# Padded value tiles, later first weights, and attention's stores on ScalarE's queue

**Trace summary.** One profiled execution on the slowest core, in us unless ns is written; L12 is line 12 of the kernel. 1 busy time (PEld: TensorE's weight loads), 2 busy tenths in 40 slices (PEclk: granted clock), 3 DMA queues, 4 the chain that ended last, 5 costly groups with the idle time before them and its releaser, 6 DMA issues.

```text
span 1080.4 us, 13963 instructions
## 1 busy us (share of the span) xinstructions
PE 1024.5 (95%) x5574; PEld 892.9 (83%) x5574; DVE 360.0 (33%) x620; ACT 313.8 (29%) x856; POOL 172.4 (16%) x127
## 2 busy tenths in 40 slices
PE   6288987999999999999999999999999999999998
PEld 4276765888888888889999988888888888999998
DVE  4099877211311131121131142233223222322322
ACT  3378666432211121121123341121112111211211
POOL 4055556543000000000004541000000000000000
PEclk7589787999999999999999999999999999999999
DMA  5344443530200020001032340002002000200000
GB/s 167 105 154 163 147 159 110 187 108 30 78 1 1 1 68 0 0 29 40 1 116 98 117 156 1 1 1 78 1 1 64 4 0 0 69 1 1 31 1 30
DMA packets 22186, 62.59 MB, mean 58 GB/s; under 512 B 1504, under 2 KB 5600, under 8 KB 22144
## 3 DMA queue, kind: packets, MB, share of 16 engines
q1 hardware_dynamic: 22144, 62.00, 17.1%
HBM read 47.84 MB, written 14.16 MB: 57 GB/s over the span
## 4 chain that ended last, share of the span: by engine, by line
PE 85%; DVE 5%; DMA 5%; SPq 2%; issue 1%; ACT 0%; DVEq 0%; ACTq 0%
PE ps L812 18%; PE ps L813 18%; PE ps L814 18%; PE ps L831 9%; PE ps L833 9%; PE ps L832 9%; DMA qk_in<-in_qk_t 3%; DMA w_raw<-in_weights 2%; DVE p_loc L533 1%; SPq L190 1%; DVE p_pool L538 1%; SPq L187 1%; PE ps L737 1%; DVE top L496 1%; PE ps L707 1%
## 5 line engine op out<-in xcount | busy, mean ns | idle before, releaser
L812 PE MATMUL ps<-x_hi,w_slot 128*128 128x512 f32 (+1 forms) x952 | 349.5, 367 | 1.8 <-DVE x_lo L585 1.8
L813 PE MATMUL ps<-x_lo,w_slot 128*128 128x512 f32 (+1 forms) x952 | 349.3, 367 | 0.0
L814 PE MATMUL ps<-x_hi,w_slot 128*128 128x512 f32 (+1 forms) x952 | 349.3, 367 | 0.0
L629 DVE TENSOR_TENSOR prod<-ps,sig 128x512 f32<-128x512 f32 (+1 forms) x120 | 76.6, 638 | 378.0 <-PE ps L814 357.4
L812 PEld LDWEIGHTS ps<-x_hi,w_slot 128*128 128x128 f32 x952 | 178.7, 188 | 24.6 <-DVE x_lo L585 2.2
L814 PEld LDWEIGHTS ps<-x_hi,w_slot 128*128 128x128 f32 x952 | 178.7, 188 | 22.1
L813 PEld LDWEIGHTS ps<-x_lo,w_slot 128*128 128x128 f32 x952 | 178.7, 188 | 22.1
L831 PE MATMUL ps<-h_hi,w_slot 128*128 128x512 f32 (+1 forms) x480 | 176.4, 367 | 0.0
L833 PE MATMUL ps<-h_hi,w_slot 128*128 128x512 f32 (+1 forms) x480 | 176.2, 367 | 0.0
L832 PE MATMUL ps<-h_lo,w_slot 128*128 128x512 f32 (+1 forms) x480 | 176.2, 367 | 0.0
L442 ACT ACTIVATE sig<-ps 128x512 f32<-128x512 f32 (+1 forms) x120 | 66.7, 556 | 356.4 <-PE ps L814 356.3
(11 more groups left out here) (76 smaller groups left out, 659.8 us busy)
## 6 DMA issues: line engine op xcount, KB each, us to landing
w_raw<-in_weights SPq DMA_DIRECT2D x24, 768.0 KB, 4.4
qk_in<-in_qk_t SPq DMA_DIRECT2D x16, 576.0 KB, 15.3
x_raw<-activations SPq DMA_DIRECT2D x6, 1024.0 KB, 6.9
vw_in<-in_v_win SPq DMA_DIRECT2D x16, 305.0 KB
vp_in<-in_v_pool SPq DMA_DIRECT2D x16, 288.0 KB
activations<-x_out SPq DMA_DIRECT2D x16, 288.0 KB, 8.1
activations<-y_out SPq DMA_DIRECT2D x3, 1024.0 KB, 5.1
x_raw<-activations SPq DMA_DIRECT2D x4, 768.0 KB, 6.7
```

Of the source, the lines that this page charges most:

```text
L629: nc.vector.tensor_tensor(prod[:, f % 2, 0:n], value, sig[:, 0:n], ALU.mult).then_inc(prod_done, 1)
L812: nc.tensor.matmul(ps[:, bank, 0:n], w[:, 0, :], x_hi[:, c, 0:n], start=(c == 0), stop=False)
L813: nc.tensor.matmul(ps[:, bank, 0:n], w[:, 0, :], x_lo[:, c, 0:n], start=False, stop=False)
L814: last = nc.tensor.matmul(ps[:, bank, 0:n], w[:, 1, :], x_hi[:, c, 0:n], start=False, stop=(c == DC - 1))
```

**Old kernel.**

| what | value |
|---|---|
| device time, median of 3 runs | 1084.77 us (1081.71 to 1085.23) |
| the profiled execution, its own time | 1082.15 us |
| its span in the profile | 1080.4 us |
| mean granted TensorE clock | 0.957 of full |
| TensorE matmul busy | 1024.5 us (95%) |
| VectorE, ScalarE, GpSimd busy | 360.0, 313.8, 172.4 us |
| the chain that ended last | TensorE 85%, VectorE 5%, DMA 5%, DMA issue 2% |
| all of the kernel's transfers, one queue | 62.0 MB, 17.1% of sixteen engines' span |

**Computes.**

```python
q_d, k_d, v_d = (t.reshape(B, H, S // 4, 4, D).mean(axis=3) for t in (q, k, v))
out_up = np.repeat(sm_attn(q_d, k_d, v_d), 4, axis=2)
mask = np.abs(pos[:, None] - pos[None, :]) < 4
scores = np.where(mask, scale * np.matmul(q, k.transpose(0, 1, 3, 2)), -1e9)
attn = softmax(scores)                       # max taken off, 1e-9 added to the sum
x = out_up + np.matmul(attn, v)              # then to (tokens, 512)
x = (1 / (1 + np.exp(-(x @ w_gate)))) * (x @ w_val) @ w_out
g = x @ w_gate2
return (g * (1 / (1 + np.exp(-g))) * (x @ w_val2)) @ w_out2
```

**Change tried.** The two value tiles get more rows (122 to 128, 72 to 80), and the host fills the added rows with zeros; the engines still read only the old rows. The transfers of the first two weight blocks are issued after SyncE's attention loop instead of before it, and ScalarE's split of the first block moves from the first unit to behind the last. ScalarE issues each unit's store, two units late, on its own DMA queue; SyncE still waits for the unit before it loads the next values.

```diff
--- before.py
+++ after.py
@@ -35,6 +35,8 @@
 ROUNDS = UNITS // AHEAD
 LAST_SKIP = QB * (BLOCKS - 1) - Q0[-1]
 QT = SD // 2
+V_ROWS = 128
+VP_ROWS = 80
 
 
 FULL = BLOCKS - 1
@@ -102,8 +104,8 @@
                 return sb(name, shape, dt, att)
 
             qk_in = ab("qk_in", [P, AHEAD, 2, SEQ])
-            vw_in = ab("vw_in", [KB, AHEAD, BLOCKS, P])
-            vp_in = ab("vp_in", [QT, AHEAD, 2, POOLED, P])
+            vw_in = ab("vw_in", [V_ROWS, AHEAD, BLOCKS, P])
+            vp_in = ab("vp_in", [VP_ROWS, AHEAD, 2, POOLED, P])
             qk_sum = ab("qk_sum", [P, 2, 2, SD])
             v_sum = ab("v_sum", [QT, 2, 2, P])
             p_loc = ab("p_loc", [QB, 2, LG, KB])
@@ -195,11 +197,6 @@
                 sp.wait_ge(scored, 2 * (u - AHEAD + 1))
                 load_qk(u, slot)
 
-            def store_unit(u, b, c, par):
-
-                sp.wait_ge(combined, u + 1)
-                sp.dma_start(act[0, c, :, bass.ds(b * SEQ, SEQ)], x_out[:, par, :]).then_inc(x_stored[par], 16)
-
             def load_weights(B):
 
                 if B >= 2:
@@ -245,26 +242,21 @@
                 load_qk(u, u)
                 load_v(u - 1, u - 1)
             load_v(AHEAD - 1, AHEAD - 1)
-            load_weights(0)
-            load_weights(1)
 
             with sp.Fori(0, BATCH - 1) as b:
                 for c in range(DC):
                     u = b * DC + c
                     refill_qk(u + AHEAD, c)
-                    store_unit(u, b, c, c % 2)
+                    sp.wait_ge(combined, u + 1)
                     load_v(u + AHEAD, c)
 
+            load_weights(0)
+            load_weights(1)
             for par in range(2):
                 sp.wait_ge(x_stored[par], 16 * DC // 2)
             load_x(0)
-            b, u = BATCH - 1, UNITS - DC
-            store_unit(u, b, 0, 0)
-            store_unit(u + 1, b, 1, 1)
             load_weights(2)
             load_weights(3)
-            store_unit(u + 2, b, 2, 0)
-            store_unit(u + 3, b, 3, 1)
             for par in range(2):
                 sp.wait_ge(x_stored[par], 16 * UNITS // 2)
             next_x(0)
@@ -302,7 +294,7 @@
             def pool_v(h, i, first=False):
 
                 u, slot, rounds, par = AHEAD * h + i, i % AHEAD, h + i // AHEAD, i % 2
-                v4 = vp_in[:, slot]
+                v4 = vp_in[0:QT, slot]
                 pool.wait_ge(v_in[slot], 32 * (rounds + 1))
                 if not first:
                     pool.wait_ge(combined, u - 1)
@@ -400,6 +392,11 @@
                 n = WIDTHS[g % TG]
                 nc.scalar.activation(x_hi[:, c, 0:n], x_raw[:, c, 0:n], ACT.Copy).then_inc(x_hi_done, 1)
 
+            def store_unit(u, b, c, par):
+
+                act_e.wait_ge(combined, u + 1)
+                act_e.dma_start(act[0, c, :, bass.ds(b * SEQ, SEQ)], x_out[:, par, :]).then_inc(x_stored[par], 16)
+
             def unit(u, par, before=True, after=True):
 
                 if before:
@@ -416,20 +413,30 @@
                                  ACT.Copy).then_inc(const_ready, 1)
             exps_full(0, 0)
             unit(0, 0, before=False)
+            for c in range(1, DC):
+                unit(c, c % 2)
+                if c > 1:
+                    store_unit(c - 2, 0, c - 2, c % 2)
+            with act_e.Fori(1, BATCH - 1) as b:
+                for c in range(DC):
+                    u = b * DC + c
+                    unit(u, c % 2)
+                    store_unit(u - 2, b - 1 if c < 2 else b, (c - 2) % DC, c % 2)
+            b = BATCH - 1
+            for c in range(DC):
+                u = b * DC + c
+                unit(u, c % 2, after=(c < DC - 1))
+                store_unit(u - 2, b - 1 if c < 2 else b, (c - 2) % DC, c % 2)
             split_hi(0)
-            with act_e.Fori(0, UNITS // 2 - 1) as h:
-                unit(2 * h + 1, 1)
-                unit(2 * h + 2, 0)
-
-            u = UNITS - 1
-            unit(u, 1, after=False)
             act_e.wait_ge(x_in, 16)
             for c in range(DC):
                 x_split_hi(0, c)
             take_full(u)
             split_hi(1)
+            store_unit(u - 1, b, DC - 2, 0)
             take_rest(u)
             split_hi(2)
+            store_unit(u, b, DC - 1, 1)
 
             def tile(g, w_first=None, w_steps=(), last=False, start=False):
                 n = WIDTHS[g % TG]
@@ -735,7 +742,7 @@
                 for blk in range(FULL):
                     for a in range(2):
                         last = nc.tensor.matmul(ps[HD * a:HD * (a + 1), OUT_BANK[0], QB * blk:QB * (blk + 1)],
-                                                vw_in[:, slot, blk, HD * a:HD * (a + 1)],
+                                                vw_in[0:KB, slot, blk, HD * a:HD * (a + 1)],
                                                 pt_loc[:, local_group(a, blk), :], start=True, stop=True)
                 last.then_inc(weighed, 1)
 
@@ -744,7 +751,7 @@
                 pe.wait_ge(pt_ready, 4 * (u + 1))
                 for a in range(2):
                     nc.tensor.matmul(ps[HD * a:HD * (a + 1), OUT_BANK[1], 0:QB - LAST_SKIP],
-                                     vw_in[:, slot, FULL, HD * a:HD * (a + 1)],
+                                     vw_in[0:KB, slot, FULL, HD * a:HD * (a + 1)],
                                      pt_loc[:, local_group(a, FULL), LAST_SKIP:QB], start=True, stop=True)
                 pe.wait_ge(v_pooled, u + 1)
                 for n in range(2):
@@ -883,8 +890,10 @@
         return np.ascontiguousarray(a.transpose(0, 1, 3, 2).reshape(UNITS, P, SEQ))
 
     by_unit = v.reshape(BATCH, DC, 2, SEQ, HD).transpose(0, 1, 3, 2, 4).reshape(UNITS, SEQ, P)
-    windows = np.stack([by_unit[:, k0:k0 + KB, :] for k0 in K0], axis=2).reshape(UNITS, KB, BLOCKS * P)
-    pooled = by_unit.reshape(UNITS, 2, QT, POOLED, P).transpose(0, 2, 1, 3, 4).reshape(UNITS, QT, 2 * POOLED * P)
+    windows = np.zeros((UNITS, V_ROWS, BLOCKS * P), np.float32)
+    windows[:, :KB] = np.stack([by_unit[:, k0:k0 + KB, :] for k0 in K0], axis=2).reshape(UNITS, KB, BLOCKS * P)
+    pooled = np.zeros((UNITS, VP_ROWS, 2 * POOLED * P), np.float32)
+    pooled[:, :QT] = by_unit.reshape(UNITS, 2, QT, POOLED, P).transpose(0, 2, 1, 3, 4).reshape(UNITS, QT, -1)
     row, col = np.arange(QB)[:, None], np.arange(KB)[None, :]
     mask = np.stack([np.where(abs(row + OFFSETS[m] - col) < POOLED, 0.0, NEG) for m in MASK_OF], axis=1)
 
@@ -900,8 +909,8 @@
     constants[:, :P] = np.eye(P)
     constants[:QB, P:] = mask.reshape(QB, -1)
     return {
-        "qk_t": np.concatenate([per_unit(q), per_unit(k)], axis=2), "v_win": np.ascontiguousarray(windows),
-        "v_pool": np.ascontiguousarray(pooled), "constants": constants,
+        "qk_t": np.concatenate([per_unit(q), per_unit(k)], axis=2), "v_win": windows,
+        "v_pool": pooled, "constants": constants,
         "weights": np.ascontiguousarray(weights),
     }
 
```

**Predicted.** The prediction took ScalarE's 24.1 us first-weight wait and late query and key loads in attention as bounds; 22 + 12.6 - 3.5, about 31 us and a little more for an earlier start, gave 1052 us, range 1040 to 1067.

**After the run.** Faster: a run takes 2.5% less time than it did.

| kernel | median, us | range, us | ratio to before, 95% interval |
|---|---|---|---|
| before | 1085.0 (4 runs) | 1081.7 to 1089.1 | |
| changed | 1057.74 (4 runs) | 1057.2 to 1060.3 | 0.9752 [0.9714, 0.9789] |

The kernel is 2.5% faster, about 27 us. The profiled execution's span is 1056.4 us against 1080.4, which is 24.0 us less; what follows accounts for those 24.0.

The account below looks back on a forecast made before the run.

Parts of the forecast that it names:

- the forecast's guess: In attention's loads: the load sits on a few DMA engines, because 122 and 72 rows divide badly over sixteen.
- The start: At the first weight transfer: moving the first weights out of ScalarE's path saves about 22 us of its 24.1 us wait.
- The pace: In attention: evenly spread padded tiles bring units from 9.05 to 8.15 us, 0.9 less over some 14 units, 12.6 us.
- The turn: At the turn to the feed-forward part: the first block's weight subtraction now precedes the activation split, costing 3.5 us.
- The stores: In attention: issuing stores costs ScalarE about 0.4 us a unit, which it has idle.
- The forecast's way to a slower kernel: In attention: late stores landing in over 8 us or blocking ScalarE; without padding gain, near 1092 us; slower given 0.03.

**Why the prediction was right in direction and range, and where its terms missed.**

The gain comes from the start. ScalarE used to wait 24.1 us for the first weights, and without that wait the first unit's output comes 26.0 us sooner; what attention gains after that, 6.3 us, is lost again before the end. Two parts of the change each remove most of the wait, so their gains do not add up. Padding the value tiles alone made the kernel 1060.8 us against 1084.6 for the kernel before in the same comparison, 23.8 us of the full 27. Issuing the first weights later, alone, made it 1065.6 us, 19.0 us less. Both together made it 1058.0 us. So padding is the stronger part: late weights add 2.9 us to it, and it adds 7.6 us to late weights. The six added rows of the value windows (122 to 128) do it: the full change with these windows alone padded took 1056.2 us, and with no padding 1071.1 us. The 122-row transfers had held up what stood behind them on SyncE's queue: query and key loads landed in 15.3 us before and in 5.1 us after.

That these transfers sit on few DMA engines was the forecast's guess, and no trace here shows single engines. What the runs show agrees with it: in the first 27 us the engines were busy 53% on average while work waited, and 94% with the padding alone. The Trainium skill, page "DMA: Bandwidth & Descriptors", section "Why a DMA increments its semaphore by 16 and not by 1", states that such a DMA runs on the largest number of engines, up to 16, that divides its rows. By that rule, as an estimate, 122 rows run on 2 engines, 72 on 12, and 80 and 128 on 16. The runs agree in kind: changing 122 to 128 gave the padding's whole gain, and 72 to 80 nothing that can be measured.

Point by point, in the span, which fell 24.0 us where the forecast's sum was 31:

- **The start: 22 us forecast, 26.0 measured.** The first output came at 29.90 instead of 55.92 us. The forecast took off 2 us for value loads that also arrive late at the start. They cost the first unit nothing: with late weights and no padding its output came at 29.49 us, 26.4 us sooner. Beside the wait of 24.1 us, ScalarE's split of the first weights, 1.5 us, left the first unit's path too. The forecast gave the term to moving the weights, but the two parts overlap: padding alone brings the first output to 37.08 us, 18.8 us sooner. The weights had been late mainly because SyncE was held up on the transfers ahead of them: it issued them at 23.8 us before and at 8.4 us with padding alone.
- **The pace: 12.6 us forecast, 6.3 measured. This is the step that failed most.** The pace is the time from one unit's output to the next. The forecast said that with loads spread evenly it falls towards VectorE's 7.9 us of work a unit, to 8.15. The loads did stop being the limit, but from the first output to the last but one the units took 121.9 us against 128.2, so 8.71 each against 9.16. VectorE's work is not a constant 7.9 us: it is 38.71 of 40 us at 8.76 us a unit, that is 8.48. Late loads had kept GpSimd's sums of queries and keys clear of VectorE's normalizations in about half of the units. On time, they run into them in 12 of 16, and there the normalization of 72x576 takes 1.49 us where it takes 0.75 undisturbed, and that of 116x244 0.92 where it takes 0.41. One added wait that holds GpSimd's sums back gave both their short durations in every unit, a pace of 8.13 us, 0.63 less, and a kernel of 1046.65 us. So this is shown by experiment, not only argued.
- **The turn: 3.5 us of loss forecast, 6.4 measured,** and the rest of the span another 1.9 longer. The turn is where attention hands over to the feed-forward part: between the last two outputs lie 15.8 us instead of 9.4. The step named the right chain, the weight split of 3.49 us on GpSimd right ahead of its activation split, and TensorE does wait 3.2 us for the latter. Two things were left out. First, the activation split itself took 6.49 instead of 4.99 us. One of its four parts took 2.80 us and the shortest 1.26, and VectorE's split of the second block (154.40 to 156.45 us) ran beside them. In all four padded kernels with late weights it took 6.45 to 6.49 us, and VectorE's split, well inside it, 2.03 to 2.05. In the other four VectorE's split began under a microsecond and a half before its end: there it took 4.98 or 4.99 us, and VectorE's 2.82 or 2.83. That the two hold each other up is read from these overlaps; no experiment moves them apart. Second, TensorE, little used around that wait, was granted a clock of 0.67 and then 0.74 over ten microseconds each. Its matmuls of 512 columns began 0.43 us apart, the 1.2 GHz level, where they had been 0.23 us apart, the 2.4 GHz level. The first thirteen of them start over 5.2 us, where 12 x 0.23 would be 2.8, so 2.4 us went there. Another 0.7 us went in the eight matmuls before the wait, which took 3.78 instead of 3.12 us.
- **The rest: 1.9 us longer, not forecast.** 1.6 of them are one more fall of the clock. Near 608 us, behind a wait of 1.8 us for VectorE that every kernel here has, the full change's matmuls of 512 columns start 0.43 us apart for a while, at a clock of 0.83 over ten microseconds. The kernel with only the windows padded has the same wait and a clock of 1.00, and its rest is 1.6 us shorter. Why the clock fell in one and not in the other stays open.
- **The stores: no cost forecast, none measured.** With padding and late weights but the stores left on SyncE the kernel took 1057.96 us against 1057.74. The forecast's way to a slower kernel was stores that leave a unit later and take over 8 us; they land in 2.2 us. ScalarE's wait of 9.1 us for the last output, ahead of its last store, costs nothing either: the kernel with the stores left on SyncE does not have it and ends at the same time.

The measured parts, 26.0 + 6.3 - 6.4 - 1.9, make the 24.0 us.

**What to carry to other kernels.**

Before asking how many bytes a queue moves, ask how many rows each transfer has: engines half idle on average and transfers that land late behind others are the sign, and a few rows of zeros may be the whole cure. Before adding up the gains of two parts, ask whether both remove the same wait: here 23.8 and 19.0 us alone made 26.7 together. When a late load is mended, look at what its lateness kept apart: the engine it released will now run beside something else. And an engine's busy time per unit is a floor only while its neighbours run at the same moments as before.

**What the runs showed of the hardware.**

VectorE's operations on two SBUF operands stretch when GpSimd works on SBUF at the same moment: 0.75 to 1.49 us (72x576), 0.41 to 0.92 us (116x244), 0.17 to 0.79 us (116x6). A reduction of the same 72x576 out of PSUM keeps its 0.74 us, also where GpSimd's sums run beside it, as with the sums held back (102.46 us beside a sum from 102.29 us). The Trainium skill, page "SBUF — State Buffer", section "Who interferes with whom", states that a VectorE instruction with two SBUF inputs contends with a GpSimd instruction that reads SBUF. The same page, section "Summary: rules for kernel authors", states that the second to issue is fully blocked until the first finishes. The traces agree with both: the delays, 0.74, 0.51 and 0.62 us, are no longer than one of GpSimd's adds (0.71 to 1.03 us), and in the units shown they come where one of them was running.

A transfer that loads badly also holds the engine that issues it: SyncE spent 8.5 and 7.2 us on single issues before, and at most 1.2 us on any of its first fourteen in the full change.
